# Diagonal of the score matrix placed by ScalarE, masked scores added by VectorE in two operations

**Profile.** One profiled execution on the slowest core, in us unless ns is written; L12 is line 12 of the kernel. 1 busy time (PEld: TensorE's weight loads), 2 busy tenths in 40 slices (PEclk: granted clock), 3 DMA queues, 4 the chain that ended last, 5 costly groups with the idle time before them and its releaser, 6 DMA issues.

```text
span 916.5 us, 14528 instructions
## 1 busy us (share of the span) xinstructions
PE 895.9 (98%) x5462; PEld 767.2 (84%) x5462; DVE 505.7 (55%) x894; ACT 419.1 (46%) x792; POOL 119.4 (13%) x99
## 2 busy tenths in 40 slices
PE   7799999999999999999999999999999999999996
PEld 4798999999999788888888888888888888888885
DVE  5999766776786766765355553343343333343332
ACT  3666645555555544554566632332332332333322
POOL 4534221111211221110011200000000000000000
PEclk9999999999999999999999999999999999999998
DMA  9642322323423422310053400200200200200001
GB/s 353 232 146 84 110 97 69 94 69 97 134 68 98 133 68 69 102 35 5 9 157 98 135 22 1 69 0 1 70 1 1 69 1 1 69 1 0 35 1 38
DMA packets 37533, 65.06 MB, mean 71 GB/s; under 512 B 2960, under 2 KB 26064, under 8 KB 37456
## 3 DMA queue, kind: packets, MB, share of 16 engines
q1 hardware_dynamic: 37456, 64.07, 21.3%
HBM read 52.36 MB, written 9.44 MB: 67 GB/s over the span
## 4 chain that ended last, share of the span: by engine, by line
PE 91%; DVE 1%; issue 0%; ACT 0%; DVEq 0%
PE acc L972 43%; PE hid L945 41%; PE att L888 2%; PE att L917 2%; PE att L904 1%; PE att L927 1%; PE att L874 1%; DVE w_raw_r L742 0%; DVE g_lo L774 0%; DVE att L698 0%; DVE act_r L764 0%; DVE suffix L663 0%; ACT squares L546 0%; DVE x_r L716 0%; ACT acc_out L648 0%
## 5 line engine op out<-in xcount | busy, mean ns | idle before, releaser
L945 PE MATMUL hid<-x_r,w_hi 128*128 128x512 f32 (+2 forms) x1248 | 357.5, 369 | 0.0
L945 PEld LDWEIGHTS hid<-x_r,w_hi 128*128 128x128 f32 x1248 | 229.0, 188 | 33.5
L972 PE MATMUL acc<-g_hi,w_hi 128*128 128x512 f32 (+2 forms) x624 | 236.2, 379 | 0.7 <-DVE g_lo L774 0.7
L972 PE MATMUL acc<-g_hi,w_raw_r 128*128 128x512 f32 (+2 forms) x624 | 230.3, 369 | 0.0
L972 PE MATMUL acc<-g_lo,w_hi 128*128 128x512 f32 (+2 forms) x624 | 230.1, 369 | 0.0
L945 PE MATMUL hid<-x_r,w_raw_r 128*128 128x512 f32 (+2 forms) x624 | 230.1, 369 | 0.0
L774 DVE TENSOR_TENSOR g_lo<-act_r,g_hi 128x512 fp32r<-128x512 f32 (+2 forms) x208 | 142.4, 685 | 67.7 <-PE acc L972 56.7
L575 ACT ACTIVATE g_hi<-act_r 128x512 fp32r<-128x512 f32 (+2 forms) x208 | 122.8, 590 | 115.3 <-DVE act_r L768 65.9
L768 DVE TENSOR_TENSOR act_r<-hid,act_r 128x512 f32<-128x512 f32 x96 | 66.4, 692 | 176.1 <-ACT act_r L601 176.1
L601 ACT ACTIVATE act_r<-hid 128x512 f32<-128x512 f32 x96 | 57.4, 598 | 189.7 <-PE hid L945 189.6
L596 ACT ACTIVATE act_c<-hid,one_half 128x384 f32<-128x384 f32 (+3 forms) x123 | 72.4, 588 | 156.6 <-PE hid L945 148.2
(11 more groups left out here) (76 smaller groups left out, 545.9 us busy)
## 6 DMA issues: line engine op xcount, KB each, us to landing
rkw<-in_rkw SPq DMA_DIRECT2D x23, 770.5 KB, 4.4
vv<-in_v SPq DMA_DIRECT2D x24, 640.0 KB, 4.1
w_raw<-in_weights SPq DMA_DIRECT2D x32, 384.0 KB, 5.7
x_scratch<-acc_out SPq DMA_DIRECT2D x24, 192.0 KB, 2.5
rkw<-x_scratch SPq DMA_DIRECT2D x24, 192.0 KB, 3.8
out<-acc_out SPq DMA_DIRECT2D x5, 768.0 KB, 3.7
x_r<-x_r SPq DMA_DIRECT2D x46, 48.0 KB, 2.3
out<-acc_out SPq DMA_DIRECT2D x3, 256.0 KB, 2.0
```

What stands on the lines that cost most here:

```text
L945: last = nc.tensor.matmul(h, w, x[:, kc, part, 0:t.width], start=kc == 0 and n == 0, stop=kc == KC - 1 and n == 2)
L972: last = nc.tensor.matmul(acc, w, g[:, f % WR, 0:t.width], start=f == 0 and n == 0, stop=f == FS - 1 and n == 2)
```

**Old kernel.**

| | us |
|---|---|
| median of 3 runs | 919.41 (918.17 to 920.86) |
| the profiled execution, its own time | 918.34 |
| its span in the profile | 916.5 |
| PE busy | 895.9 (98%) |
| DVE busy | 505.7 (55%) |
| ACT busy | 419.1 (46%) |
| POOL busy | 119.4 (13%) |

**Reference program.**

```python
for t in range(S):
    cur = np.einsum('bhd,bhe->bhde', u[None] * kt, vt)
    y[:, :, t] = np.einsum('bhd,bhde->bhe', rt, state + cur)
    state = wt[:, :, :, None] * state + np.einsum('bhd,bhe->bhde', kt, vt)
...
h = x @ w_in          # layer 1: g = h, 0 or (h + 1)**2 / 4 by range
return g @ w_out      # layer 2: g = h * sigmoid(1.702 * h)
```

**Modification.** ScalarE writes each head's scaled identity into its 128 columns of `a_sb`, eight ACTIVATE instructions in a chunk, as soon as `own` is there; VectorE then adds the masked scores of a bank to it with one 512-wide operation, two in a chunk. The eight fused VectorE operations are gone. `a_ready` counts two in a chunk rather than eight.

```diff
@@ -247,6 +247,7 @@
             rk_done = att("rk_done")
             urk_done = att("urk_done")
             own_done = att("own_done")
+            own_placed = att("own_placed")
             aa_done = att("aa_done")
             y_done = att("y_done")
             u_done = att("u_done")
@@ -546,6 +547,17 @@
                         nc.scalar.activation(squares[:, :], prod[:, :, :].rearrange("p j c -> p (j c)"), ACT.Square,
                                              accum_out=seen[:, 2, c:c + 1]).then_inc(range_taken, 1)
 
+                    def place_own(c):
+
+                        wait(act, own_done, c + 1)
+                        wait(act, masks_made, 2)
+                        wait(act, y_done, c)
+                        for hh in range(2):
+                            for j in range(NJ):
+                                h = hh * NJ + j
+                                nc.scalar.activation(a_sb[:, hh, j * C:(j + 1) * C], ident[:, :], ACT.Copy, scale=own[:, h:h + 1]
+                                                     ).then_inc(own_placed, 1)
+
                     def natural_keys(c):
                         wait(act, tk_done, kept(c) + 1)
                         wait(act, u_done, kept(c))
@@ -602,6 +614,7 @@
 
                     due = by_step(("result_hi", lambda c: FINISH[c] + 1, range(1, CHUNKS)),
                                   ("natural", lambda c: between(c, 0.19), [c for c in range(1, CHUNKS) if keeps(c)]),
+                                  ("place_own", lambda c: between(c, 0.5), range(1, CHUNKS)),
                                   ("suffix_range", lambda c: max(FINISH[c - 1], 0), range(1, CHUNKS)),
                                   ("prod_range", lambda c: FINISH[c - 1] + 1, range(1, CHUNKS)))
 
@@ -610,6 +623,7 @@
                         suffix_range(0)
                         prod_range(0)
                         natural_keys(0)
+                        place_own(0)
                         result_hi(0)
                     else:
                         split_x_hi(FIRST)
@@ -633,6 +647,8 @@
                                 for stage, c in due.get(s, ()):
                                     if stage == "natural":
                                         natural_keys(c)
+                                    elif stage == "place_own":
+                                        place_own(c)
                                     elif stage == "suffix_range":
                                         suffix_range(c)
                                     elif stage == "prod_range":
@@ -687,7 +703,7 @@
                     def own_sums(c):
 
                         wait(dve, urk_done, c + 1)
-                        wait(dve, a_ready, c * H)
+                        wait(dve, own_placed, c * H)
                         nc.vector.tensor_reduce(out=own[:, :], in_=part_rk(c).rearrange("p (h d) -> p h d", d=D),
                                                 op=ALU.add, axis=mybir.AxisListType.X).then_inc(own_done, 1)
 
@@ -698,17 +714,12 @@
                             nc.vector.tensor_tensor(pairs(a_banks[hh][:, :]), pairs(a_banks[hh][:, :]),
                                                     before[:, :, :].to_broadcast([P, NJ, C]), ALU.mult).then_inc(a_masked, 1)
 
-                    def add_own(c):
+                    def add_scores(c):
 
                         wait(dve, a_masked, (c + 1) * 2)
-                        wait(dve, own_done, c + 1)
-                        wait(dve, y_done, c)
-                        for j in range(NJ):
-                            for hh in range(2):
-                                cols = slice(j * C, (j + 1) * C)
-                                h = hh * NJ + j
-                                nc.vector.scalar_tensor_tensor(a_sb[:, hh, cols], ident[:, :], own[:, h:h + 1], a_banks[hh][:, cols],
-                                                               ALU.mult, ALU.add).then_inc(a_ready, 1)
+                        wait(dve, own_placed, (c + 1) * H)
+                        for hh in range(2):
+                            nc.vector.tensor_tensor(a_sb[:, hh, :], a_banks[hh][:, :], a_sb[:, hh, :], ALU.add).then_inc(a_ready, 1)
 
                     def result_lo(c):
                         x, cols = x_hl[tile_of[c].index % 2], in_tile(c)
@@ -805,7 +816,7 @@
                                   ("own", lambda c: between(c, 0.38), range(1, CHUNKS)),
                                   ("suffix", lambda c: between(c - 1, 0.38), range(2, CHUNKS)),
                                   ("scores", lambda c: between(c, 0.65), range(1, CHUNKS)),
-                                  ("add_own", lambda c: between(c, 0.8), range(1, CHUNKS)),
+                                  ("add_scores", lambda c: between(c, 0.8), range(1, CHUNKS)),
                                   ("queries", lambda c: FINISH[c - 1], range(2, CHUNKS)))
 
                     if chunked:
@@ -815,7 +826,7 @@
                         queries(0)
                         own_sums(0)
                         scores(0)
-                        add_own(0)
+                        add_scores(0)
                         suffixes(1)
                         next_state(0)
                         queries(1)
@@ -840,8 +851,8 @@
                                         scores(c)
                                     elif stage == "own":
                                         own_sums(c)
-                                    elif stage == "add_own":
-                                        add_own(c)
+                                    elif stage == "add_scores":
+                                        add_scores(c)
                                     elif stage == "queries":
                                         queries(c)
                             if f > 0 and not t.raw:
@@ -868,7 +879,7 @@
                     def transpose_keys(c):
                         wait(pe, masks_made, 2)
                         wait(pe, k_dec_done, c + 1)
-                        wait(pe, a_ready, c * H)
+                        wait(pe, a_ready, c * 2)
                         for j in range(NJ):
                             cols = slice(j * P, (j + 1) * P)
                             last = nc.tensor.transpose(tk_bank(c)[:, cols], k_dec[c % 2][:, cols], ident[:, :])
@@ -894,7 +905,7 @@
                         b = c % 2
                         if c > 0:
                             wait_result(pe, c - 1)
-                        wait(pe, a_ready, (c + 1) * H)
+                        wait(pe, a_ready, (c + 1) * 2)
                         wait_v(pe, c)
                         if not restarts(c):
                             wait(pe, state_ready, kept(c))
```

**Forecast.** TensorE was taken to bound the kernel except near the start; four early chunks save 3.4 us, of which about 2 us count: 919.4 - 2.0 = 917.4 us, between 915.0 and 920.2 us.

**Outcome.** The edit hardly moved the run time (+0.34%).

| | before | after |
|---|---|---|
| median, us | 919.15 (917.81 to 920.86, 20 runs) | 922.16 (919.99 to 924.34, 20 runs) |
| ratio, 95% interval | | 1.0034 (1.0028 to 1.0041) |
| span of the profiled execution, us | 916.5 | 922.4 |
| DVE busy / ACT busy, us | 505.7 / 419.1 | 487.8 / 472.3 |
| mean granted clock of the profiled execution | 0.997 | 0.991 |

The kernel became 3.0 us slower. Its span is 5.9 us longer than that of the profiled execution of before, twice the difference of the medians.

The account below looks back on a forecast made before the run.

Parts of the forecast that it names:

- TensorE bounds the kernel from 100 us on, and changes to the later chunks bring nothing there: From 100 us TensorE is busy without a gap; of 24 savings some 18 fall where it is full and bring nothing.
- VectorE saves 0.86 us a chunk, from 2.15 to 1.29 us: VectorE's additions: eight fused operations, 2.15 us a chunk, give way to two 512-wide ones, 1.29 us like the masking ones.
- ScalarE gains at most 2.2 us a chunk: ScalarE's eight added 128x128 operations, taken at 0.27 us each, cost at most 2.2 us a chunk.
- Most of it is hidden in ScalarE's waiting for VectorE: Placement starts once own sums are there, VectorE still having a scan and gate; ScalarE is idle 16.0 of 50 us.
- Chunk 0's saving is swallowed by a later wait for a transfer: At chunk 0 the saving brings nothing, since VectorE soon waits for a transfer until 23.24 us anyway.
- Of about 3.4 us saved in four chunks some 2 us come out: Four chunks between 25 and 75 us save 4 x 0.86 = 3.4 us; a little over half, about 2 us, shortens the run.
- The way to the other side: Placement delays ScalarE's next high part and relu: 5.4 us, 924.8 us if unhidden, 922 half hidden; slower by over 0.3%: 0.12.

**Why the prediction was wrong.**

ScalarE was given eight ACTIVATE instructions a chunk that place the diagonal (the placement), and VectorE's additions became lighter; the forecast was 2 us faster, and it came out 3.0 us slower, 922.16 us against 919.15. The main cause of the 3 us is ScalarE's added work, eight instructions of 387 ns, 2.44 us a chunk. It stands in ScalarE's fixed order ahead of the relu and square that VectorE's next gate (its part of the nonlinearity) waits for, and it costs in the first seven chunks, where TensorE still waits on both engines. With one of the eight left, the other seven heads' diagonal left out, and everything else as in the change, the kernel took 917.26 us (0.9981 of before, 0.9972 to 0.9991), against 922.16 with eight (1.0034): the seven others cost 0.53%, about 4.9 us. That the amount of ScalarE's work is the cause is shown by this run; that it acts by its place in the order is read from the timelines of chunks 1 to 3, and no run put it elsewhere.

Point by point:

- *TensorE bounds the kernel from 100 us on, and changes to the later chunks bring nothing there.* Right. With chunks 7 to 23 alone in the new form it took 918.83 us against 918.89 of before.
- *VectorE saves 0.86 us a chunk, from 2.15 to 1.29 us.* Right: 51.7 us became 30.8 us over 24 chunks, 0.87 each. And it was worth something: with the placement kept and the eight fused operations put back, the kernel took 926.52 us (1.0079), so the lighter additions gave some 4.1 us beside the placement.
- *ScalarE gains at most 2.2 us a chunk.* Too small, a mis-sized term. It was taken from a copy of 0.27 us out of PSUM; the placement reads the identity and a per-partition scale from SBUF and took 387 ns, eight of them in a row 2.43 us. The Trainium skill, "ScalarE: Activation LUTs", section "What ACT_TABLE_LOAD costs", gives an ACTIVATE on a 128-row tile with N elements a row as 186 ns + 0.833 ns times N, 93 ns more for each [128,1] pointer operand, and an overlap of 93 ns between neighbours. An estimate from these figures is 386 ns for one and 2.44 us for eight; the trace agrees.
- *Most of it is hidden in ScalarE's waiting for VectorE.* This is the step that failed: with the placement added and VectorE's eight old operations kept, the kernel took 926.52 us (1.0079 of before), so the placement laid some 7.3 us open, more than the 4.1 us that the lighter additions gave. ScalarE was idle for 16.0 us from 25 to 75 us, but not at the point where the placement was put. There its inputs were ready: in the whole trace it waited 2.2 us ahead of placements, 2.1 of them at chunk 0. So the placement ran at once and pushed back the relu and square behind it: at chunk 2 that relu began 2.23 us later than before, the square ahead of the placement only 0.44 us later. VectorE then stood idle for 1.25 us ahead of its gate, more than the 0.86 us it saved in the addition after it; with one placement it did not wait there, and TensorE's wait for that chunk's scores was 1.13 us rather than 2.29.
- *Chunk 0's saving is swallowed by a later wait for a transfer.* Half right: the transfer swallowed what happened there, but that was a loss. With nothing else for VectorE to do, more than half of ScalarE's 2.44 us lay open: VectorE waited 1.38 us for the placement, and its two additions ended 0.23 us later than the eight did before, although they could have begun 0.23 us sooner. VectorE's scan behind the transfer then started at 23.02 us, at 23.24 us before.
- *Of about 3.4 us saved in four chunks some 2 us come out.* In the kernel with one of the eight placements 1.6 us did (917.26 us against 918.89): the forecast describes a kernel without most of ScalarE's new work.
- *The way to the other side* was named by its mechanism, 5.4 us if nothing is hidden, "half hidden, 922", and given 0.12. The mechanism is what happened. That 922 lies next to the measured 922.16 is in part luck: it halves the net 5.4 us. With half of the 2.2 us hidden and the whole saving kept, the same sum gives 4 x (1.1 - 0.86) = 1.0 us and 920.4.

The granted clock is a by-effect. In the profiled execution of the changed kernel it fell behind TensorE's waits of 2.63 and 2.29 us. With matmuls that nobody reads put into both waits, the clock stayed at 0.996 to 0.998 in all executions and the kernel took 921.46 us (1.0031, 1.0019 to 1.0043). And among executions with a mean clock of 0.996 or more the medians are 921.7 us for the changed kernel and 918.1 us before.

How the loss divides among chunks 0 to 6 is not settled. With chunk 3 alone in its old form the median time was that of after, 921.77 us, but the median span from first to last instruction was 917.8 us, against 920.45 after and 916.7 before: five of the six executions spent 3.4 to 4.6 us outside the span, elsewhere 1.5 to 2.3 us, and no run shows on what.

**What to carry to other kernels.**

An engine's idle time over a stretch is no room for new work; look at the one place in its order where the work goes, whether its inputs are late there, and who waits for the next instruction behind it. When work moves from one engine to another and both feed each other in turn, price the whole round: here 0.86 us was taken from VectorE and 2.44 us given to ScalarE. The Trainium skill, "Perfetto Trace Analysis", section "Optimizing Scalar/DVE Operations", says that if VectorE is saturated, handing some work to ScalarE may make sense; this case is one where it did not, although VectorE was busy 47.2 of 50 us and ScalarE 34.0: the handed work took nearly three times what it saved, and it stood ahead of what VectorE waits for.

**What the runs showed of the hardware.**

Some VectorE operations that start while GpSimd is at work end only after it: in the kernel after, the 128x256 subtraction with both inputs in SBUF that started at 61.84 us ended at 63.88, GpSimd's operation beside it at 63.61; alone it takes 0.41 us. Others are not held up: before, a gate whose second input lies in PSUM started at 59.21 us, 0.01 us after a GpSimd operation of 1.84 us, and took 0.41 us. The Trainium skill, "SBUF — State Buffer", section "Who interferes with whom", says that a VectorE instruction with two SBUF inputs contends with a GpSimd one that reads SBUF, and that the later one blocks; these rows agree with it. With VectorE's order some 3 us later than before and GpSimd's 2.5 us, another of VectorE's operations was the stretched one.

The clock's fall hung on small differences: after a wait of 2.00 us in the trace of before the chunk's values ran at full rate (1.09 us), after one of 2.29 us in the kernel after they took 1.97 us. The length of the wait alone does not give the size of the loss: with the placement and VectorE's old operations together the wait was 3.14 us, and the same values took 1.38 us.
